# Attention: the moves of the head results issued by ScalarE, the broadcast of the reciprocals ahead of SP's wait for the split of q and k

**Profile.** One profiled execution on the slowest core, in us unless ns is written; L12 is line 12 of the kernel. 1 busy time (PEld: TensorE's weight loads), 2 busy tenths in 40 slices (PEclk: granted clock), 3 DMA queues, 4 the chain that ended last, 5 costly groups with the idle time before them and its releaser, 6 DMA issues.

```text
span 919.0 us, 12931 instructions
## 1 busy us (share of the span) xinstructions
PE 891.5 (97%) x4416; PEld 766.7 (83%) x4416; DVE 377.7 (41%) x731; ACT 282.9 (31%) x585; POOL 371.0 (40%) x371
## 2 busy tenths in 40 slices
PE   4999998999999999999999999999999999999998
PEld 4999998998888888888888888888888888788886
DVE  4988886887611121212121212021121212755563
ACT  3888886877610111111111111010101111222222
POOL 4575854464681036702046602067310288411110
PEclk9999999999999999999999999999999999999999
DMA  8776678555250002300002100012100022000001
GB/s 231 180 184 156 161 187 212 143 138 129 63 229 0 0 0 76 106 0 0 0 15 99 68 0 0 0 46 91 46 0 0 0 68 68 12 22 13 23 23 46
DMA packets 25641, 65.21 MB, mean 71 GB/s; under 512 B 5537, under 2 KB 7713, under 8 KB 25481
## 3 DMA queue, kind: packets, MB, share of 16 engines
q1 hardware_dynamic: 25224, 63.84, 24.8%
q10 hardware_dynamic: 384, 0.98, 0.4%
HBM read 36.80 MB, written 3.31 MB: 44 GB/s over the span
## 4 chain that ended last, share of the span: by engine, by line
PE 93%; DVE 3%; issue 3%; ACT 1%; POOL 1%; SPq 0%; DMA 0%; DVEq 0%; ACTq 0%; POOLq 0%
PE bank L1061 9%; PE bank L1062 9%; PE bank L1075 9%; PE bank L1074 9%; PE bank L1063 9%; PE bank L1076 9%; PE bank L1019 7%; PE bank L996 7%; PE bank L1007 6%; PE bank L1122 2%; PE bank L1124 2%; PE bank L1123 2%; PE bank L980 2%; PE bank L1096 2%; PE bank L1094 2%
## 5 line engine op out<-in xcount | busy, mean ns | idle before, releaser
L893 DVE SCALAR_TENSOR_TENSOR g_lo<-bank,g_hi 128x512 fp32r<-128x512 f32 x96 | 66.4, 692 | 344.2 <-ACT g_hi L733 344.2
L733 ACT ACTIVATE g_hi<-bank 128x512 fp32r<-128x512 f32 x96 | 57.4, 598 | 456.9 <-PE bank L1063 456.9
L581 POOL TENSOR_TENSOR y_acc<-y_acc,y_part 128x512 f32<-128x512 f32 x48 | 60.9, 1304 | 274.3 <-DVE y_part L899 274.3
L823 DVE TENSOR_SCALAR_CACHE_REDUCE masked<-bank 128x768 f32<-128x768 f32 x96 | 91.7, 956 | 26.4 <-PE bank L996 20.8
L685 ACT ACTIVATE pt_hi<-bank 128x384 fp32r<-128x384 f32 x192 | 84.7, 491 | 45.8 <-PE bank L1007 45.6
L830 DVE TENSOR_TENSOR pt_lo<-bank,pt_hi 128x384 fp32r<-128x384 f32 x192 | 97.4, 549 | 2.5 <-ACT pt_hi L685 2.3
L676 ACT ACTIVATE prob<-masked,row_min 128x768 f32<-128x768 f32 x96 | 90.3, 940 | 4.5 <-DVE masked L823 3.9
L1007 PE MATMUL bank<-ident,prob 128*128 128x128 f32 x576 | 80.8, 275 | 2.3 <-DVE pt_lo L830 2.1
L1007 PEld LDWEIGHTS bank<-ident,prob 128*128 128x128 f32 x576 | 69.6, 142 | 7.3 <-DVE pt_lo L830 3.3
L1061 PE MATMUL bank<-x_hi,wa_hi 128*128 x192 | 74.8, 390 | 0.0
L1062 PE MATMUL bank<-x_lo,wa_hi 128*128 x192 | 74.7, 389 | 0.0
(11 more groups left out here) (137 smaller groups left out, 1683.5 us busy)
## 6 DMA issues: line engine op xcount, KB each, us to landing
w_raw<-weights_in SPq DMA_DIRECT2D x40, 512.0 KB, 3.3
q_hihi<-q_hi SPq DMA_DIRECT2D x30, 192.0 KB, 3.7
k_raw<-k_t SPq DMA_DIRECT2D x8, 384.0 KB, 5.3
v_raw<-v_in SPq DMA_DIRECT2D x8, 384.0 KB, 5.0
k_himask<-k_hi SPq DMA_DIRECT2D x16, 192.0 KB, 4.3
k_hilo<-k_hi SPq DMA_DIRECT2D x16, 192.0 KB, 4.5
k_hilo<-k_lo SPq DMA_DIRECT2D x16, 192.0 KB, 4.9
rec_wide<-rec_rows SPq DMA_DIRECT2D x16, 192.0 KB, 3.8
```

What stands on the lines that cost most here:

```text
L823: dve.tensor_scalar(halves(masked[k % 3][:]), slot(r), CLAMP, None, ALU.min, ALU.min, accum_out=row_min[:, k % 3:k % 3 + 1]).then_inc(slot ...
```

**Timings so far.**

- time, median of 3: 917.36 us (914.9 to 918.72)
- the profiled execution: its own time, its span: 921.09 us, 919.0 us
- PE / DVE / ACT / POOL busy over the span: 97% / 41% / 31% / 40%
- busy in the 40 us from 60 to 100: PE, DVE, ACT, POOL: 40.00, 35.69, 33.93, 27.06 us
- busy in the 40 us from 140 to 180: PE, DVE, ACT, POOL: 36.33, 30.46, 28.49, 16.44 us
- granted PE clock, 60 to 100 and 140 to 180: 1.00 and 0.96
- SP's wait for POOL's `q_lo` (L399): 48.5 us in 7 waits
- start of SP's first move of q after that wait: 51.38, 80.28, 109.74, 139.65, 169.85, 199.70 us
- start of PE's sums of bits (L980), once in a pair: 55.32, 82.64, 110.01, 138.60, 171.30, 199.61 us
- issue of the DMA L348 / L354, median (longest): 0.52 (0.87) / 0.74 (0.98) us

**Task.**

```python
# attention over 16 (batch, head) pairs, 768 tokens, head_dim 64
q_bits = einsum('bhsd,dk->bhsk', q, proj) > 0        # 6 bits: the bucket of a token
k_bits = einsum('bhsd,dk->bhsk', k, proj) > 0
mask = q_bucket[:, :, :, None] == k_bucket[:, :, None, :]
scores = where(mask, q @ k.T / sqrt(D), -1e9)
attn = exp(scores - max(scores))
attn = attn / (sum(attn) + 1e-9)
x = (attn @ v) as (1536 tokens, 512)
# four experts, 512 -> 1024 -> 512, weighted by probabilities; then one layer 512 -> 1024 -> 512 with SoLU and norm
for e in range(4):
    y += p[:, e:e+1] * (relu(x @ w1[e]) @ w2[e])
```

**Modification.** ScalarE issues the three DMAs that bring the head results together (`pv_cross`, `pv_even`): one in the step with `u % 4 == 2`, two in that with `u % 4 == 0`, after the step's last copy of a turned block. SP no longer issues them. SP issues the broadcast of the reciprocals at the top of its loop, ahead of its waits for `operands_free`, `q_prepared` and `k_prepared`, and waits for the broadcast before it stores the next reciprocals.

```diff
-            def move_even(i):
-                sp.wait_ge(pv_copied, 4 * i + 2)
-                if i >= 1:
-                    sp.wait_ge(x_added, i)
-                sp.dma_start(pv_cross[0:D, :], pv_even[i % 2][D:P, :]).then_inc(pv_moved, 16)
-
-            def move_odd(i):
-                sp.wait_ge(pv_copied, 4 * i + 4)
-                sp.wait_ge(pv_moved, 48 * i + 16)
-                sp.dma_start(pv_cross[D:P, :], pv_odd[0:D, :]).then_inc(pv_moved, 16)
-                sp.dma_start(pv_even[i % 2][D:P, :], pv_odd[D:P, :]).then_inc(pv_moved, 16)
-
             def store_reciprocals(i):
                 sp.wait_ge(rec_turned_done, i + 1)
+                if i >= 1:
+                    sp.wait_ge(rec_in, 32 * i)
                 sp.dma_start(rec_rows.rearrange("c (b r) -> b c r", r=32), rec_turned[:]).then_inc(rec_out, 16)
...
             for i in range(PAIRS):
                 more = i + 1 < PAIRS
+                if i >= 1:
+                    spread_reciprocals(i - 1)
                 if more:
                     operands_free(2 * i + 2)
                     sp.wait_ge(q_prepared, i + 2)
                     sp.wait_ge(k_prepared, i + 2)
                     move_q(0)
-                if i >= 1:
-                    spread_reciprocals(i - 1)
-                if more:
                     move_k(0)
-                if i >= 1:
-                    move_odd(i - 1)
                 if more:
                     sp.wait_ge(v_prepared, 2 * i + 2)
                     load_v(i + 1)
...
-                move_even(i)
...
             spread_reciprocals(PAIRS - 1)
-            move_odd(PAIRS - 1)
...
+            def move_pv(u):
+                i = u // 4
+                act.wait_ge(pv_copied, u + 1)
+                if u % 4 == 1:
+                    if i >= 1:
+                        act.wait_ge(x_added, i)
+                    act.dma_start(pv_cross[0:D, :], pv_even[i % 2][D:P, :]).then_inc(pv_moved, 16)
+                if u % 4 == 3:
+                    act.wait_ge(pv_moved, 48 * i + 16)
+                    act.dma_start(pv_cross[D:P, :], pv_odd[0:D, :]).then_inc(pv_moved, 16)
+                    act.dma_start(pv_even[i % 2][D:P, :], pv_odd[D:P, :]).then_inc(pv_moved, 16)
...
                 turned_hi(u, 4)
                 turned_hi(u, 5)
+                if u % 4 in (0, 2) and u >= 1:
+                    move_pv(u - 1)
                 if u + 2 < STEPS:
                     exp_tile(u + 2, 0)
             copy_pv(STEPS - 1)
+            move_pv(STEPS - 1)
```

**Outcome.** Faster: a run takes 1.0% less time than it did.

The kernel with the change takes 908.77 us (median of 6 runs, 908.52 to 909.74), the kernel before, over all its 6 runs of this comparison, 917.92 us (914.9 to 922.75). The ratio is 0.9896, with a 95% interval of 0.9872 to 0.992: 9.15 us less. The profiled execution after took 908.57 us with a span of 906.6 us. That of before had taken 921.09 us, 3.2 us more than its median, so the two traces differ by more (12.5 us) than the medians do.

What follows compares the result with a forecast made beforehand. The prediction took the attention to be bound by the loop of SP's moves and GpSimd's split, slower than TensorE. From 917.4 us it took 11.5 us for waits and slow stretches and added 1 us for ScalarE: 907 us, range 903 to 912.5.

Steps and rivals of the forecast that it cites:

- a loop of SP and GpSimd, slower than TensorE: In the attention, SP's moves, their landing and GpSimd's split take 28.9 to 30.2 us a pair, against TensorE's 27.3 us.
- TensorE's waits of 7.8 us for operands: In the attention from 120 us on, four TensorE waits for operands, 7.8 us in all, should all go.
- the 3.4 us of issue time of the broadcast and the odd moves: Between SP's wait and the mask moves, removing these issues saves about 3.4 us with gaps, leaving about 26.5 us.
- 11.5 us of waits and slow stretches: In the attention, gaps between sums of bits exceed 27.35 us a pair by some 11.5 us in all, to be gained.
- The slow stretches behind the waits: After each wait TensorE runs slower for a while, at a granted clock of 0.96 from 140 to 180 us.
- 1 us lost on ScalarE: ScalarE's 24 DMA issues in the attention mostly fit its idle time; 1 us is lost in all.
- the strongest way to a slower time: ScalarE has no slack where it issues; late exponentials cost TensorE 18 us in eight pairs: 924 us; slower by over 0.5%: 0.05.

**Why the prediction was right.**

It said 907 us, between 903 and 912.5, and faster by over 0.5%; 908.8 us was measured against 917.9. The mechanism was right. The number is helped a little by two errors of size in opposite directions: it took off 11.5 us for waits, which was too much, and added 1 us for ScalarE, which was not lost. The steps, one by one:

**Right: what bounded the attention was a loop of SP and GpSimd, slower than TensorE.** SP moves the parts of q and k to where TensorE reads them, GpSimd then splits the next q and k, and SP waits for that split. One lap, from SP's first move of q for one pair to that for the next, took 29.7 us; TensorE needs 27.35 us for a pair. After the change a lap takes 27.4 us, and TensorE's waits of 7.8 us for operands in the profiled execution are zero. That the stretch between the end of SP's wait and the last landing is the cause is shown from both sides. With the broadcast alone taken out of it the kernel takes 909.6 us, with the broadcast and the two odd moves taken out but all issued by SP 909.9 us. With the change in place and four DMAs of 192 KB, which do no work, put into the same stretch it takes 923.7 us.

**Main cause of the measured gain: work of SP's stretch was moved into time in which SP only waited, above all the broadcast of the reciprocals.** The broadcast's move alone gives a ratio of 0.9905 (0.9882 to 0.9927), the whole change 0.9896 (0.9872 to 0.992). The moves on ScalarE alone give 0.9951 (0.9932 to 0.9969), 914.6 us. The parts don't add up: 9.0 and 3.9 us, against the median of the kernel before on their chip (918.58 us), and 9.15 us together. SP's laps may lag behind TensorE by some microseconds before TensorE waits (by 3.9 us over five laps with the broadcast's move alone, without a wait for operands), and once the laps stay within that, or come down to TensorE's own 27.35 us, there is nothing more to gain. GpSimd, which waits long for the head results, is not the way to the gain: with the broadcast's move alone it still waits 46.5 us for them in the attention (52.0 before). The prediction treated the change as one sum and did not see that its smaller half would do.

**Right in size, wrong in what it is made of: the lap was to fall by the 3.4 us of issue time of the broadcast and the odd moves, to 26.5 us.** The lap fell by 2.3 us only, because TensorE's own pace now holds it: SP waits 1.7 us a lap for TensorE, 0.7 before. Without these waits the loop would take 25.6 us a lap, against 29.0 before (estimates, from the laps and the waits in them), and that is 3.4 us less. But the issues don't account for it one to one. The broadcast and the odd moves took 3.5 us of issue a lap in the stretch. The issues that stayed there took 12.6 us a lap before and take 14.6 us now, so SP's issuing became only 1.5 us shorter. From SP's last issue of an operand to GpSimd's next split it took 5.8 us before and takes 4.2 us now, another 1.6 us. Added DMAs show the same two parts. Four tiny DMAs with 3.4 us of issue lengthen the loop by 2.4 us by the same estimate (the lap by 0.9 us); the same four with 192 KB each by 4.0 us (2.5 us); 512 KB on ScalarE's queue, with no issue of SP, by 2.2 us (1.0 us). Both the time SP takes to issue and the load on the DMA engines, which are 82 to 90% busy in the stretch before and after, go into it. The Trainium skill, "DMA: Bandwidth & Descriptors", section "Issuing engines are not separate DMA queues", says that DMAs issued from different engines share the same 16 DMA engines, so that another issuer saves only the time to issue. The runs agree: with everything issued by SP, and broadcast and odd moves ahead of its wait, the time is 909.9 us, with ScalarE as issuer 908.8 us.

**Mis-sized: 11.5 us of waits and slow stretches.** That sum came from one profiled execution of 921.1 us and was taken off a median of 917.4 us. Between the two profiled executions the attention did shorten by 12.6 us (its end moved from 249.2 to 236.6 us), but that execution of before was 3.2 us slower than the median, and so much of the sum is missing from the median. The slow stretches behind the waits went as said: the granted clock from 140 to 180 us rose from 0.96 to 1.00.

**Mis-sized the other way: 1 us lost on ScalarE.** Nothing measurable is lost. Each issue costs ScalarE 0.47 to 0.91 us, partly under an activation that is still running; in the pair looked at, the two issues delay the next exponential by 0.73 us where TensorE sums the bits and ScalarE would wait for it anyway. TensorE's waits for ScalarE and VectorE in the attention fell from 2.7 to 1.5 us. With this the strongest way to a slower time, 924 us through late exponentials, fell too.

**Open:** why the two odd moves taken out of the stretch bring less (913.1 us with them alone on ScalarE) than the two broadcasts of the same size (909.6 us). The difference is not in SP's issues, which take 14.4 us a lap in the stretch without the odd moves and 14.9 us without the broadcast. It is in the landing: from SP's last issue of an operand to GpSimd's next split 5.8 against 4.6 us. What makes the landing longer was not found. The laps, 28.5 and 28.1 us, are near the point at which TensorE begins to wait, where small differences count.

**What to carry to other kernels.**

Before pricing a reordering of DMAs, find the loop through queue, landing and preparing engine, take its period from the starts of one recurring issue, and compare it with the period of the engine that should be the bound; only the excess, less the lead, is to be gained, and a part of a change may already earn it. Look also for waits of the loop for the bound engine: a lap that contains them is no longer the loop's own, and work that is added there costs less than it would elsewhere until they are used up. In the queue that closes such a loop, put transfers that nobody in the loop needs ahead of its long wait rather than behind it; order does this without another issuing engine. Take the loss from a trace relative to that execution's own time, not to the median.

**What was not expected of the hardware.**

- Tiny DMAs cost nearly as much to issue as large ones: 12 rows of 64 bytes took SP 0.76 us (median; 0.74 to 1.61), 64 rows of 3 KB 0.83 us (0.59 to 1.59).
- The time of an issue is not fixed by what is issued: SP's issues from its first move of q to its last operand, without those that the change moved or a run added, took 12.6 us a lap before, 14.6 us after the change, 13.0 us with the four tiny DMAs among them and 15.2 us with 512 KB more on ScalarE's queue.
- ScalarE's issue of a move of 64 rows of 3 KB took 0.47 us in nearly every case (0.47 to 0.50 for the first odd move), SP's of the same move 0.48 to 0.98 us in its crowded queue.
- A single DMA of 768 KB in two slabs of 96 rows delayed loads of 384 KB on the other queue to 18 to 20 us at 64% busy DMA engines, and cost 76 us over seven pairs; one of 512 KB in one slab of 128 rows cost 6 us.
- Kernels whose laps overrun TensorE's lead vary from run to run (before 914.9 to 922.75 us, moves alone 910.67 to 917.3 us); those that don't wait stay within 1.4 us (908.52 to 909.74, 909.4 to 910.05, 909.01 to 910.36 us).
